# The opening of an attention and expert kernel dealt in another order

### What does this kernel compute?

```python
# q, k, v: 8 batches x 8 heads x 576 x 64
k_p, v_p = k.reshape(B, H, 72, 8, D).mean(3), v.reshape(B, H, 72, 8, D).mean(3)
scores = (q @ k_p.T) / sqrt(D)
attn = exp(scores - scores.max(-1)); attn /= attn.sum(-1) + 1e-9
x = (attn @ v_p) as 4608 tokens x 512            # tokens x (heads * head_dim)
h = x @ w_in                                     # w_in 512 x 2048
x = (h * sigmoid(h)) @ w_out                     # w_out 2048 x 512
# then: tokens with x @ w_skip > 0 go to one expert of 8 (argmax of x @ w_gate),
# relu(x @ w1[e]) @ w2[e], times its softmax weight, is added to x
```

### Which lines change?

Batch 1's first key half is folded by GpSimd (`fold_second_keys`) and its second half by VectorE, both ahead of the dense stage, where VectorE folded both in step 0. The first input slices of the weights come ahead of the first output slices (`weight_piece`). The calls at the 24 points of `opening` are dealt anew on each engine; the loads, and the lists ahead of the dense stage, change with them. Values of batch 2, second half, are loaded and folded in block 1. In the `opening` functions only the new side is shown below; the old is in the code above.

```diff
     return 1 if n == 0 else 2 + 4 * (n - 2) + 2 * is_value + half
+
+
+def key_turn(n, half):
+
+    return half + 1 if n == 0 else 2 * n + half
+
+
+def weight_piece(i):
+
+    return ((0, 0), (1, 0), (0, 1), (1, 1))[i] if i < 4 else divmod(i, 2)
+
+
+def pieces_for(f, is_out):
+
+    return 1 + (((0, 2), (1, 3))[f][is_out] if f < 2 else 2 * f + is_out)
 
...
                     if half == 1:
-                        sp.wait_ge(k_summed, 2 * n + 1)
...
                         load_weight(9)
                         load_weight(10)
                         store_x(0)
+                    if f == 2:
+                        load_weight(11)
+                        load_queries(2, 0)
+                        load_keys(2, 1)
                         store_x(1)
...
+                    if f == 3:
                         load_queries(2, 1)
...
+                        load_queries(2, 2)
+                    if f == 4:
                         store_x(2)
...
                         load_values(2, 0)
...
+                    if f == 5:
                         load_queries(2, 3)
...
                         load_queries(2, 4)
...
                 load_first(2, v_v, 0, 1)
                 load_queries(0, 3)
                 load_weight(0)
+                load_queries(0, 4)
+                load_first(4, k_v, 1, 1)
                 load_weight(1)
-                load_queries(0, 4)
                 load_first(3, k_v, 1, 0)
-                load_first(4, k_v, 1, 1)
                 load_weight(2)
                 load_weight(3)
                 load_queries(1, 0)
@@ -443,8 +455,10 @@
                 load_weight(4)
                 load_weight(5)
                 load_queries(1, 2)
+                load_weight(6)
                 load_first(5, v_v, 1, 0)
-                load_weight(6)
+                load_weight(7)
+                load_keys(2, 0)
                 load_first(6, v_v, 1, 1)
                 for b in range(NB):
                     for f in range(FA):
@@ -452,6 +466,8 @@
                         if b == 0:
                             opening(f)
                             continue
+                        if b == 1 and f == 0:
+                            load_values(2, 1)
                         if p0 == 0 and tau < THIRDS:
                             third(tau)
...
                 def transpose_keys(n):
-                    pe.wait_ge(k_summed, 2 * n + 2)
+                    pe.wait_ge(k_summed, key_turn(n, 1))
+                    if n == 1:
+                        pe.wait_ge(k_first, 3)
                     for gg in range(PAIRS):
                         last = nc.tensor.transpose(p_x[:, gg * KEYS:(gg + 1) * KEYS],
                                                    k_sum[:, 2 * gg:2 * gg + 2, :].rearrange("j h d -> j (h d)"), ident[0:KEYS, 0:KEYS])
...
                 def opening(p):
...
+                    if p == 0:
                         pe.wait_ge(x_lo_done, UNITS * 2)
+                        transpose_q(1, 0)
+                    if p == 1:
+                        pe.wait_ge(qT_copied, NT + 1)
                         transpose_keys(1)
                     if p == 4:
                         pe.wait_ge(k_blk_ready, 2)
...
+                        transpose_q(1, 1)
+                        scores(1, 0, 0)
                     if p == 5:
...
                         scores(1, 0, 1)
+                    if p in (6, 7):
+                        transpose_probs(0, 3, p - 6)
+                    if p == 7:
                         pe.wait_ge(qT_copied, NT + 2)
...
                         transpose_q(1, 2)
...
+                    if p in (8, 9):
+                        scores(1, 1, p - 8)
+                    if p in (10, 11):
+                        scores(1, 2, p - 10)
+                    if p == 10:
                         pe.wait_ge(qT_copied, NT + 3)
                         transpose_q(1, 3)
...
+                    if p in (12, 13):
+                        scores(1, 3, p - 12)
+                        transpose_probs(0, 4, p - 12)
+                    if p == 12:
                         pe.wait_ge(qT_copied, NT + 4)
                         transpose_q(1, 4)
...
+                    if p in (14, 15):
+                        scores(1, 4, p - 14)
+                        if p == 14:
+                            pe.wait_ge(qT_copied, NT + 5)
+                        values(2, p - 14)
+                    if p in (16, 17):
+                        transpose_probs(1, 0, p - 16)
+                    if p == 17:
+                        pe.wait_ge(x_lo_done, UNITS * 3)
                         transpose_keys(2)
...
+                    if p in (18, 19):
+                        transpose_probs(1, 1, p - 18)
+                    if p == 18:
                         pe.wait_ge(k_blk_ready, 3)
                         transpose_q(2, 0)
...
+                    if p in (19, 20):
+                        scores(2, 0, p - 19)
+                    if p == 20:
                         pe.wait_ge(qT_copied, 2 * NT + 1)
+                    if p in (20, 21):
+                        values(3, p - 20)
+                    if p == 22:
+                        pe.wait_ge(x_lo_done, UNITS * 4)
                         transpose_q(2, 1)
...
+                        transpose_probs(1, 2, 0)
+                    if p == 23:
+                        scores(2, 1, 0)
                         pe.wait_ge(qT_copied, 2 * NT + 2)
...
+                        transpose_q(2, 2)
                         scores(2, 1, 1)
...
                 def third(tau, p):
...
                             pe.wait_ge(pT_copied, 6)
                             pe.wait_ge(x_lo_done, UNITS * 2)
                         if b == 0:
-                            pe.wait_ge(w_lo_done, 2 * f + 2)
+                            pe.wait_ge(w_lo_done, pieces_for(f, 1))
                     for j in js:
                         if f == FA:
...
+                        if not is_out:
                             act.wait_ge(h_ready, step_a(NB - 1, slot_of(f)) + 1)
                         else:
                             act.wait_ge(g_used, step_a(NB - 1, slot_of(f)) + 1)
...
+                    nc.scalar.activation((win, wout)[is_out][0][:, slot_of(f), :], stage[r], ACT.Copy).then_inc(w_hi_done, 1)
                 def opening(p):
...
+                    if p == 0:
+                        copy_qT(1, 0)
+                    if p == 2:
                         block_keys(1)
...
+                    if p == 4:
+                        copy_qT(1, 1)
                     if p in (6, 7):
...
+                        copy_pT(0, 3, p - 6)
+                    if p == 7:
                         copy_qT(1, 2)
...
+                    if p == 10:
                         copy_qT(1, 3)
...
+                        exp(0, 4)
                         exp(1, 0)
                         exp(1, 1)
...
+                    if p in (12, 13):
+                        copy_pT(0, 4, p - 12)
+                    if p == 12:
                         copy_qT(1, 4)
...
+                    if p in (14, 15):
+                        high_x(2, p - 14)
+                    if p in (16, 17):
+                        copy_pT(1, 0, p - 16)
+                    if p == 17:
                         block_keys(2)
...
+                    if p in (18, 19):
+                        copy_pT(1, 1, p - 18)
+                    if p == 18:
                         copy_qT(2, 0)
...
                         for t in (2, 3, 4):
                             exp(1, t)
...
+                    if p in (20, 21):
+                        high_x(3, p - 20)
+                    if p == 22:
+                        copy_qT(2, 1)
+                        copy_pT(1, 2, 0)
+                    if p == 23:
                         copy_qT(2, 2)
...
                 def third(tau, p):
...
                 copy_pT(0, 1, 0)
                 copy_pT(0, 1, 1)
                 copy_qT(0, 4)
+                high_weight(1)
                 copy_pT(0, 2, 0)
                 copy_pT(0, 2, 1)
                 high_x(0, 0)
                 high_x(0, 1)
                 high_x(1, 0)
                 high_x(1, 1)
-                high_weight(1)
-                exp(0, 3)
-                exp(0, 4)
                 high_weight(2)
                 high_weight(3)
+                exp(0, 3)
                 for b in range(NB):
                     for f in range(FA):
...
                             opening(4 * f)
                             opening(4 * f + 1)
                             silu(step_a(b, f))
+                            opening(4 * f + 2)
                             if f < 4:
                                 high_weight(2 * f + 4)
                                 high_weight(2 * f + 5)
-                            opening(4 * f + 2)
                             opening(4 * f + 3)
                             continue
                         if tau < THIRDS:
...
```

(167 more changed lines are left out.)

22 lines of the change are left out of this document (removed).

### Where does the old version spend its time?

The page is one execution under the profiler, slowest core; times in us unless marked ns, Lnnn a source line. Parts: engine busy times, 40 slices in busy tenths (PEclk is TensorE's granted clock), DMA queues, the critical chain, the costliest instruction groups (busy, mean ns, idle before and its releaser), DMA issues. The chain is left out here.

```text
span 1423.2 us, 20252 instructions
## 1 busy us (share of the span) xinstructions
PE 1337.0 (94%) x7016; PEld 1149.5 (81%) x7016; DVE 741.9 (52%) x1767; ACT 503.6 (35%) x960; POOL 232.1 (16%) x210
## 2 busy tenths in 40 slices
PE   5689999999999999999999999999588999999897
PEld 4567888888888899999999999999476777777676
DVE  6565565554541135656676565676676222223743
ACT  3445454553553232121222212123274222223733
POOL 3543543412320110000000000000100000000000
PEclk9789999999999999999999999999789999999999
DMA  9626656445412382321022332121487111111721
GB/s 206 158 70 172 160 143 156 130 136 134 121 66 75 118 291 87 113 100 59 31 89 101 111 112 74 41 81 68 166 290 263 38 45 37 45 38 45 273 76 39
DMA packets 136032, 162.22 MB, mean 114 GB/s; under 512 B 45042, under 2 KB 90098, under 8 KB 135952
## 3 DMA queue, kind: packets, MB, share of 16 engines
q1 hardware_dynamic: 130832, 148.99, 34.2%
q0 software_dynamic: 5120, 12.19, 2.3%
HBM read 109.05 MB, written 56.98 MB: 117 GB/s over the span
## 5 line engine op out<-in xcount | busy, mean ns | idle before, releaser
L729 PE MATMUL p_h<-x_hi,win_hi 128*128 128x384 f32 x768 | 266.1, 347 | 0.0
L1175 DVE TENSOR_TENSOR g_lo<-g_full,g_hi 128x384 fp32r<-128x384 f32 x192 | 119.5, 623 | 276.9 <-ACT g_hi L1022 276.9
L729 PE MATMUL p_h<-x_hi,win_lo 128*128 128x384 f32 x768 | 260.3, 339 | 0.0
L729 PE MATMUL p_h<-x_lo,win_hi 128*128 128x384 f32 x768 | 259.4, 338 | 0.0
L1020 ACT ACTIVATE g_full<-p_h 128x384 f32<-128x384 f32 x192 | 94.0, 490 | 406.7 <-PE p_h L729 406.5
L759 PE MATMUL p_y<-wout_hi,g_hi 128*128 128x512 f32 x576 | 232.2, 403 | 0.0
L759 PE MATMUL p_y<-wout_hi,g_lo 128*128 128x512 f32 x576 | 227.5, 395 | 0.0
L759 PE MATMUL p_y<-wout_lo,g_hi 128*128 128x512 f32 x576 | 227.2, 394 | 0.0
L1654 PE MATMUL pe_y<-e,hT 128*128 128x512 f32 x672 | 173.6, 408 | 16.4 <-DVE hT L1739 16.4
L1269 DVE CUSTOM_DVE_ANT_0 product<-rows,w_score 128x512 f32<-128x512 f32 x297 | 186.8, 688 | 0.0
L1643 PE MATMUL pe_h<-e,exT 128*128 128x512 f32 x672 | 170.8, 403 | 2.0 <-DVE exT L1726 2.0
(11 more groups left out here) (163 smaller groups left out, 1430.9 us busy)
## 6 DMA issues: line engine op xcount, KB each, us to landing
e_raw<-in_moe_w SPq DMA_DIRECT2D x64, 512.0 KB, 5.1
xT_hi<-x_hi SPq DMA_DIRECT2D x24, 384.0 KB, 4.0
xT_lo<-x_lo SPq DMA_DIRECT2D x24, 384.0 KB, 4.7
y_half<-y_sb SPq DMA_DIRECT2D x12, 768.0 KB, 5.1
x_hi<-xT_hi SPq DMA_DIRECT2D x12, 768.0 KB, 6.2
x_lo<-xT_lo SPq DMA_DIRECT2D x12, 768.0 KB, 7.9
rows<-y_half SPq DMA_DIRECT2D x12, 768.0 KB, 4.6
out<-rows SPq DMA_DIRECT2D x12, 768.0 KB, 4.4
```

The lines of the kernel that those rows point to most:

```text
L729: last = nc.tensor.matmul(p_h[s % 2][:, 0:BT], win[pw][:, slot, ch * P:(ch + 1) * P], x[px][:, ch, cols], start=ch == 0 and i == 0, stop=c ...
L1175: nc.vector.tensor_tensor(g[s % G_RING][1][:], g_full[s % 2][:], g[s % G_RING][0][:].bitcast(F32), ALU.subtract).then_inc(g_lo_done, 1)
```

### How long did it take before?

| | before |
|---|---|
| median of 3 runs | 1427.43 us |
| lowest of them | 1423.52 us |
| the profiled execution | 1425.02 us |
| its span | 1423.2 us |
| TensorE busy in the span | 1337.0 us (94%) |
| VectorE busy | 741.9 us (52%) |
| ScalarE busy | 503.6 us (35%) |
| GpSimd busy | 232.1 us (16%) |

### What was expected?

TensorE was taken to set the time, with the change acting in the opening where it still waits. Gains of 6.9 + 4.4 + 1.7 = 13 us less 2 and 3 us net 8 us from 1425 or 1427: 1418 us, between 1407 and 1429.

### What happened to the run time?

The kernel needs nearly the same time, 0.45% less.

| | before | after |
|---|---|---|
| median | 1425.17 us (5 runs) | 1417.58 us (5 runs) |
| range of the runs | 1423.52 to 1427.43 us, and one of 3377.54 us | 1416.9 to 1419.92 us |
| profiled execution, its span | 1425.02, 1423.2 us | 1419.92, 1418.1 us |
| TensorE busy | 1337.0 us | 1335.6 us |

The ratio is 0.9955, 95% interval 0.9943 to 0.9967, which is 4.7 to 8.1 us; by the medians it is 7.6 us less. The run of 3377.54 us is left out of the ratio. The profiled execution of the changed kernel was the slowest of its five; it shows 5.1 us of the gain.

The account below looks back on a forecast made before the run.

Parts of the forecast that it names:

- the 6.9 us: In 33 to 42 us, TensorE's one wait for tile 3's normalised scores, delivered late by GpSimd; claimed removed, 6.9 us gained.
- gross gain of 13 us: Opening: 6.9 us for tile 3's scores, 4.4 us from the clock and 1.7 us of key wait.
- costs of 5 us: VectorE's key fold ahead of the dense stage and new short waits, taken off the gross gain as 2 and 3 us.
- the wait for batch 2's keys stays: TensorE's 3.5 us wait likely stays, since that fold still stands just ahead of its transposes.
- about 4.4 us: In 42 to 54 us, half of TensorE's 8.78 us busy at 1.2 GHz saved, if the gap lowers the clock.
- the wait for batch 1's keys, 1.7 us, goes: Of TensorE's 5.2 us waiting for folded keys, all but the longest, 3.5 us, claimed to go.
- about 3 us, of which 1.35 us was idle: Cost of one key fold's three additions on VectorE ahead of the first x_lo, partly filling 1.35 us of idle time.
- its way to 1432 us: VectorE's fold waits for its load, dense stage starts 5 us later, TensorE waits again, clock drops there; slower: chance 0.02.
- short waits, some 2 to 4 us: New short waits that the respread scores would meet, costing 2 to 4 us in all.
- 13 - 2 - 3 us: Net sum for the opening: gross gain less the two costs, claimed as 8 us faster.

### Why was the prediction right in its sum and wrong in its terms?

**The main cause.** The kernel became 7.6 us faster (0.9955, 0.9943 to 0.9967) because the calls of the opening are dealt anew, so that TensorE no longer stands 6.9 us before the transposes of tile 3's scores. With the new dealing alone, both key folds back in step 0, it took 1415.89 us against 1424.36 us of before, 8.5 us less, which is all of the gain. In its profile TensorE's waits from 33 to 160 us are 21.5 us for 24.7 us, since waits of 5.5 us for batch 1's keys and 5.8 us for tile 4's scores are new and the 6.9 us and many small ones are gone; the other part, 4.9 us by an estimate, is work that no longer stands at the low clock (worked out below). With the early folds alone it took 1427.47 us, 3.1 us more. And with nothing but tile 3's normalisation moved ahead of two weight pieces in the kernel before, the wait fell from 6.9 to 3.3 us and the time by 4.6 us. With the weights back in their old order the changed kernel took 1416.61 us: no share of theirs can be seen. The new order of the other loads was not run apart from the dealing.

**Right: the place, the direction and the size of the sum.** The forecast was 1418 us, 8 us less, from a gross gain of 13 us and costs of 5 us. It was also right that the 6.9 us are no slack, and that the wait for batch 2's keys stays: 3.5 us before, 3.4 us after. That the sum came out within 1 us is luck, as its terms show.

**Mis-sized: "about 4.4 us" from the clock.** The prediction took it that with the gap the low clock would go, and halve the 8.78 us of work that stood at 1.2 GHz. These are all stretches of a low clock between 20 and 160 us, cut at their edges to half a microsecond, in the kernel before and then in the one after (length, busy us of TensorE, its weight loads, VectorE, ScalarE and GpSimd, granted clock, DMA share, GB/s):

```profile
37.00:54.50 17.50, 9.82 (x40) 8.44 (x41) 8.91 (x10) 6.62 (x13) 8.46 (x6) 0.51 0.46 101
74.50:78.50 4.00, 4.00 (x16) 3.29 (x15) 2.85 (x8) 0.99 (x2) 3.22 (x3) 0.57 0.98 273
84.50:92.00 7.50, 5.98 (x25) 5.78 (x26) 2.67 (x4) 2.00 (x4) 1.09 (x1) 0.54 0.32 85
115.50:119.50 4.00, 3.40 (x11) 2.92 (x12) 0.86 (x1) 1.36 (x3) 3.81 (x3) 0.57 0.34 115
```

```profile
34.50:45.00 10.50, 8.47 (x36) 7.21 (x37) 6.97 (x16) 3.92 (x7) 4.77 (x5) 0.51 0.60 152
65.00:72.50 7.50, 5.15 (x23) 4.98 (x24) 3.46 (x7) 0.98 (x2) 3.44 (x3) 0.54 0.63 163
85.50:89.50 4.00, 4.00 (x16) 3.21 (x16) 0.56 (x1) 2.35 (x6) 0.00 (x0) 0.57 0.56 147
102.50:106.50 4.00, 3.33 (x12) 3.36 (x13) 2.44 (x7) 0.00 (x0) 2.49 (x3) 0.57 0.56 135
```

TensorE did 23.2 us of its work in them before and 21.0 us after. Dense products begin 0.32 us apart at the low clock and 0.17 us apart at the high one, so by an estimate half of the difference, 1.1 us, is what the clock gave, and 0.7 us of it in the first stretch. The step that failed is that with this gap the low clock goes: another gap, 5.3 us ahead of 35.72 us, had taken its place, and the 5.8 us up to 67.35 us brought a low stretch of its own. With the new dealing alone there were also two gaps, of 5.5 and 5.8 us, but only 13.4 us of work stood in the low stretches, 9.8 us less than before, and half of that, 4.9 us by the same estimate, is about the size that was forecast. With both folds early and VectorE's moved behind the x_lo it was 11.7 us. So VectorE's early fold goes with most of the loss; the last 3.3 us of the changed kernel's 21.0 us are a stretch that another execution did not have (below).

**Wrong: "the wait for batch 1's keys, 1.7 us, goes".** The total of 5.2 us for folded keys was split by the name of the wait alone. In the kernel before, the transposes of batch 1's keys have no wait; the other wait is for batch 3's keys, 100 us later:

```profile
50.40 0.69 PE L542 MATMUL p_x<-ident,k_sum 72*128 72x72 f32 x4
...
148.71 0.44 PE L542 MATMUL p_x<-ident,k_sum 72*128 72x72 f32 x4 [1.66 <-DVE k_sum L1130]
```

After the change it is still there, 1.07 us at 144.39 us. The term was worth 0.6 us, and not by the early keys of batch 1.

**Mis-sized: the folds ahead of the dense stage, "about 3 us, of which 1.35 us was idle".** The three additions took 2.28 + 2.71 + 1.37 = 6.4 us, against 1.21 + 0.69 + 0.42 = 2.3 us where GpSimd is idle: the first ran beside GpSimd's low parts of weights (until 29.87 us), the other two beside its fold of the other half. The first x_lo, the low part of the dense stage's input, came 4.6 us later, the first dense product 7.3 us later (40.62 for 33.31 us), as the products and score matmuls between them also ran at the low clock. Taken away alone, with VectorE's fold moved behind the x_lo, this cost was 4.9 us: the changed kernel fell from 1417.58 to 1412.64 us. The prediction had named a dense stage that starts 5 us late, with the low clock moved there, as its way to 1432 us. The stage did start late, by 7.3 us; but VectorE did not wait for its load, its additions were slow, and the time fell all the same.

**Mis-sized: the "short waits, some 2 to 4 us".** One of them is 5.8 us, for tile 4's scores, which GpSimd normalises only behind two pieces of weights. Put ahead of them, the wait was 2.7 us and the kernel took 1414.65 us. Against it stand small waits of before that went: for copied probabilities 4.3 to 0.8 us, for subtracted scores 4.3 to 2.6 us, for a load of queries 2.5 us to nothing. These were no terms of the sum, and they offset much of the errors in the costs.

Added up for the profiled executions, TensorE's waits from 33 to 160 us come to 24.7 us before and 21.3 us after. Gained are 6.9 us (tile 3's scores), 0.7 us (keys), 1.1 us (clock) and 9.2 us of small waits (the 3.5 + 1.7 + 2.5 us above and 1.5 us for an x_lo and for copied queries); lost are 5.3 us, 5.8 us and 2.3 us in three small new waits. That is 4.5 us, beside the 4.3 us by which TensorE's transposes of batch 3's keys come earlier. Against the forecast's 13 - 2 - 3 us, 4.3 us of gain were not there, 9.2 us were not counted, and the costs were 13.4 us for 5. The errors offset each other, and the agreement with 1418 us rests on that. What each of the small waits is worth by itself was not run.

Why the medians show 2.5 us more than the profiled pair stays open in part. The profiled execution of the changed kernel was its slowest, and in it the clock fell during a wait of 1.94 us. With the weights back in their old order, all else as in the changed kernel, the same wait, of 1.95 us, left the clock at 1.00, and that execution took 1416.69 us for 1419.92. The changed kernel, then the one with the old order of the weights:

```profile
103.17 1.30 PE L582 MATMUL p_s<-k_blk,qT 128*128 128x144 f32 x4 [1.94 <-DVE probs L1162]
```

```profile
102.78 0.73 PE L582 MATMUL p_s<-k_blk,qT 128*128 128x144 f32 x4 [1.95 <-DVE probs L1162]
```

From there to the next transposes, at 107.28 and 105.45 us, it took 4.11 us and 2.67 us, so 1.4 us are the clock's.

### What carries over to other kernels?

When an engine waits for one late product, deal it other work that is ready; here the new dealing alone gave all of the gain, and moving the producer two instructions forward in its own list gave 4.6 us of it without any dealing. Work moved ahead of a stage must not stand in front of what starts the stage: the same fold, begun 6.4 us later in VectorE's list (35.12 for 28.67 us), was worth 4.9 us. When a wait goes, look at where the next one stands: the stretch at the low clock goes only if no other gap takes its place. Before a total of waits is priced, look at where each of them stands in the timeline.

### What did the runs show of the hardware?

VectorE and GpSimd held each other up whole instructions at a time. VectorE's addition at 30.99 us, which takes 0.69 us alone, took 2.71 us: it ended at 33.70 us, 0.55 us after GpSimd's addition, which ran from 29.96 to 33.15 us. With VectorE's fold moved away, GpSimd's first addition took 2.35 us instead of 3.19 us. With the early folds alone, VectorE's first addition began at 29.45 us, 0.23 us ahead of GpSimd's, and took 1.21 us, as alone; GpSimd's took 3.18 us, and VectorE's second addition then 2.72 us. The Trainium skill, "SBUF — State Buffer", section "SBUF: two separate sides", says that the two engines share one pair of ports, that a VectorE operation with two inputs in SBUF and a GpSimd operation that reads SBUF lock it against each other: the one that starts first has it for the whole instruction, and the other blocks. The traces agree: VectorE's addition at 30.99 us ended 0.55 us behind GpSimd's, and of the two that began 0.23 us apart the first was not slowed.

The granted clock fell to 1.2 GHz during or right behind each of the longer waits, wherever these stood: the 6.9 us up to 41.46 us, the 3.5 us up to 86.02 us and the 2.5 us up to 116.10 us in the kernel before, and the 5.3 us up to 35.72 us, the 5.8 us up to 67.35 us and the 3.4 us up to 85.04 us in the kernel after. So a gap that was moved took its stretch at 1.2 GHz with it. With shorter waits it fell in some executions and not in others. The 1.94 us up to 103.17 us in the changed kernel and the 2.26 us up to 73.37 us in the kernel before each had a stretch at 1.2 GHz with them (from 102.5 and from 74.5 us). The same wait of 1.95 us with the old order of the weights had none, and neither had the same wait of 2.29 us with tile 3's scores normalised earlier (up to 70.17 us). The length of the wait alone did not decide it.
